# Moving the first two segments' decay products from VectorE to GpSimd, and reordering the start of a recurrence

**Profile.** The page is one execution under the profiler, slowest core; times in us unless marked ns, Lnnn a source line. Parts: engine busy times, 40 slices in busy tenths (PEclk is TensorE's granted clock), DMA queues, the critical chain, the costliest instruction groups (busy, mean ns, idle before and its releaser), DMA issues. The chain is left out here.

```text
span 1482.5 us, 40880 instructions
## 1 busy us (share of the span) xinstructions
PE 1294.8 (87%) x16814; PEld 1177.1 (79%) x16814; DVE 936.5 (63%) x1619; ACT 656.1 (44%) x1453; POOL 278.1 (19%) x238
## 2 busy tenths in 40 slices
PE   4468788787989873999999999999949999999998
PEld 3357576666767663999999999999938888888987
DVE  8969485784837007577887878878734444455433
ACT  3334343343543222366776766667613332333332
POOL 1015251432522211211111111111033022020000
PEclk9988787887889975799999999999979999999999
DMA  8572535536242302678777787788612011010000
GB/s 232 137 165 92 144 123 127 171 110 155 87 111 86 113 26 66 186 229 266 229 239 255 222 267 221 248 243 234 218 56 60 19 37 52 3 53 18 0 18 18
DMA packets 158556, 197.77 MB, mean 133 GB/s; under 512 B 62581, under 2 KB 117085, under 8 KB 158429
## 3 DMA queue, kind: packets, MB, share of 16 engines
q1 hardware_dynamic: 133492, 147.96, 33.5%
q10 hardware_dynamic: 19657, 29.90, 6.6%
q0 software_dynamic: 5280, 18.03, 4.3%
HBM read 171.53 MB, written 24.31 MB: 132 GB/s over the span
## 5 line engine op out<-in xcount | busy, mean ns | idle before, releaser
L347 DVE TENSOR_TENSOR prod<-Tl,Lt 128x1 f32<-128x1 f32 (+30 forms) x186 | 143.9, 774 | 59.5 <-DMA Lt<-lscr 53.4
L1295 DVE TENSOR_TENSOR gf<-psM,low 128x512 f32<-128x512 f32 x96 | 66.3, 691 | 181.2 <-ACT low L1333 169.5
L1333 ACT ACTIVATE low<-psM 128x512 f32<-128x512 f32 x96 | 57.5, 599 | 244.4 <-PE psM L1391 223.7
L1001 PE MATMUL psE<-w2h,hh 128*128 128x320 f32 x496 | 155.7, 314 | 0.0
L1003 PE MATMUL psE<-w2h,hl 128*128 128x320 f32 x496 | 153.3, 309 | 0.0
L1002 PE MATMUL psE<-w2l,hh 128*128 128x320 f32 x496 | 153.2, 309 | 0.0
L986 PE MATMUL psE<-xh,w1h 128*128 128x256 f32 x496 | 141.3, 285 | 1.9 <-DVE xh L835 1.9
L987 PE MATMUL psE<-xl,w1h 128*128 128x256 f32 x496 | 141.1, 284 | 0.0
L988 PE MATMUL psE<-xh,w1l 128*128 128x256 f32 x496 | 141.0, 284 | 0.0
L1088 POOL DMA_INDIRECT xs<-xrow,src x62 | 60.9, 983 | 409.5 <-PE psE L970 371.0
L835 DVE TENSOR_TENSOR w2l<-w2t,w2h 128x320 fp32r<-128x320 f32 x248 | 121.9, 492 | 17.5 <-ACT w2h L830 17.5
(11 more groups left out here) (184 smaller groups left out, 3125.3 us busy)
## 6 DMA issues: line engine op xcount, KB each, us to landing
w2t<-in_w_dram SPq DMA_DIRECT2D x31, 1280.0 KB, 6.8
w1t<-in_w_dram SPq DMA_DIRECT2D x31, 1024.0 KB, 8.7
w1t<-in_w_dram SPq DMA_DIRECT2D x62, 256.0 KB, 9.4
Vd<-in_vG_dram ACTq DMA_DIRECT2D x44, 320.0 KB, 5.3
ysort<-ys SPq DMA_DIRECT2D x31, 320.0 KB, 4.9
RV<-in_rvE_dram ACTq DMA_DIRECT2D x44, 208.0 KB
P<-in_wR_dram SPq DMA_DIRECT2D x24, 209.6 KB
U<-in_wE_dram SPq DMA_DIRECT2D x24, 209.6 KB
```

What stands on the lines that cost most here:

```text
L347: mark(nc.vector.tensor_tensor(prod[:, 0:t, 0:t], Tl[:, 0:t, CH - t:CH], Lt[:, t:t + 1, CH - t:CH].to_broadcast([128, t, t]), ALU.mult))
L1001: mm(o, hh[:, f, sl], w2h[:, f, :], start=(f == 0), stop=False)
```

**Old kernel.**

| | before |
|---|---|
| time, median of 3 (lowest to highest) | 1484.37 us (1483.76 to 1488.64) |
| profiled execution: time, span | 1484.37 us, 1482.5 us |
| VectorE busy, 0 to 26 / 26 to 48.5 / 48.5 to 82.1 us | 22.98 / 18.28 / 31.48 us |
| GpSimd busy in the same stretches | 3.73 / 4.16 / 0.72 us |
| TensorE busy in the same stretches | 4.22 / 17.44 / 10.80 us |
| product of 104x1024 on VectorE, on GpSimd (mean) | 1.22 us, 2.2 us |
| product of 104x512 (one of four of make_K) on VectorE, on GpSimd (mean) | 0.68 us, 1.47 us |

**Reference program.**

```python
state = zeros((B, H, D, D))
for t in range(S):                       # S = 768, D = 40
    y[:, :, t] = einsum('bhd,bhde->bhe', rt, state)
    Sa = einsum('bhde,bhe->bhd', state, at)
    state = state * wt[:, :, None, :] - einsum('bhd,bhe->bhde', Sa, bt) + einsum('bhd,bhe->bhde', vt, kt)
x = moe(y)      # top 2 of 8 experts, 320 -> 1024 -> 320
out = moe2(x)   # 320 -> 2048 -> 320, leaky relu
```

**Change tried.** The products of segments 0 and 1 (AT, BT, KT) go from VectorE to GpSimd, all but the two of BT of segment 0. VectorE starts the inverse of segment 0 right after the first scans; 24 of its 63 pieces (the two memsets, twelve products and eleven reductions) come ahead of `suffix(1)` and `prefix(1)`, the others behind. SyncE issues the loads of P, AT, BT and KT of segment 1 behind the transfers of LbS and Lt of segment 0; AT and BT of segment 1 were issued by ScalarE between its copies before. The loads of BT and AT of segment 0 change places, and `suffix(1)` waits for the whole of P instead of quarter by quarter.

```diff
--- before.py
+++ after.py
@@ -132,7 +132,7 @@
                 sp.wait_ge(q["v_U"], 4 * s)
                 sp.wait_ge(q["v_end"], s)
                 for h in range(4):
-                    sp.dma_start(P[:, 4 * h:4 * h + 4, :], wR[s][:, 4 * h:4 * h + 4, :]).then_inc(q["l_p" if s > 1 else f"l_p{h}"], 16)
+                    sp.dma_start(P[:, 4 * h:4 * h + 4, :], wR[s][:, 4 * h:4 * h + 4, :]).then_inc(q["l_p"], 16)
 
             def wide_a(s):
                 for c in range(4):
@@ -189,14 +189,16 @@
             for h in range(4):
                 sp.dma_start(P[:, 4 * h:4 * h + 4, :], wR[0][:, 4 * h:4 * h + 4, :]).then_inc(q[f"l_p{h}"], 16)
             decays(0)
+            wide_b(0)
             wide_a(0)
-            wide_b(0)
             wide_k(0)
             decays(1)
-            suffix_in(1)
             out_half(0, 0)
             out_half(0, 1)
             to_lanes(0)
+            suffix_in(1)
+            wide_a(1)
+            wide_b(1)
             wide_k(1)
             chunk(0)
             chunk(1)
@@ -268,10 +270,16 @@
                 t = Gpb[:, :, :, :].rearrange("p b h m -> p (b h) m")
                 tt(t, t, neg_m[:, :].rearrange("p (o t) -> p o t", o=1).to_broadcast([128, 8, 128]), ALU.mult).then_inc(q["g_gp"], 1)
 
+            make_A(0, 0)
+            make_A(0, 1)
+            make_K(0)
             pool.wait_ge(q["l_c"], 80)
             for c in range(4):
                 mask_lk(0, c)
-
+            for j in range(2):
+                make_A(1, j)
+                make_B(1, j)
+            make_K(1)
             def logits(s):
                 pool.wait_ge(q["a_row"], 4 * s + 4)
                 tt(LGh[:, :, :], LGp[:, :, 0:2, :].rearrange("p b h e -> p b (h e)"),
@@ -308,15 +316,14 @@
                 dve.wait_ge(q["v_dve"], chain[0])
 
             def suffix(s):
-                if s > 1:
-                    dve.wait_ge(q["l_p"], 64 * (s - 1))
                 if s:
+                    dve.wait_ge(q["l_p"], 64 * s)
                     dve.wait_ge(q["v_U"], 4 * s)
                 mark(nc.vector.memset(start[:, 0:NB * (SC + 1):SC + 1], 1.0))
                 need()
                 for h in range(4):
-                    if s < 2:
-                        dve.wait_ge(q[f"l_p{h}"], 16 * s + 16)
+                    if s == 0:
+                        dve.wait_ge(q[f"l_p{h}"], 16)
                     nc.vector.tensor_tensor_scan(flat(P[:, 4 * h:4 * h + 4, :]), flat(P[:, 4 * h:4 * h + 4, :]),
                                                  start[:, :], 0.0, ALU.mult, ALU.add).then_inc(q["v_P"], 1)
                 dve.wait_ge(q["v_P"], 4 * (s + 1))
@@ -375,40 +382,23 @@
             nc.vector.memset(ps[:, :, :], 0.0).then_inc(q["z_v"], 1)
             nc.vector.memset(start[:, :], 0.0).then_inc(q["z_v"], 1)
             dve.wait_ge(q["z_v"], 2)
-
-            def make_AB(s):
-                tt = nc.vector.tensor_tensor
-                for j in range(2):
-                    if j == 0:
-                        dve.wait_ge(q[f"l_a{s}"], 64)
-                        dve.wait_ge(q["v_U"], 4 * (s + 1))
-                    t = AT[:, s, 2 * j:2 * j + 2, :, :]
-                    tt(t, t, U[:, s, :, 64 * j:64 * j + 64].rearrange("p g (c t) -> p c g t", c=2), ALU.mult).then_inc(q["e_A"], 1)
-                    if j == 0:
-                        dve.wait_ge(q[f"l_b{s}"], 64)
-                    t = BT[:, s, 2 - 2 * j:4 - 2 * j, :, :]
-                    tt(t, t, P[:, :, 64 - 64 * j:128 - 64 * j].rearrange("p g (c t) -> p c g t", c=2), ALU.mult).then_inc(q["e_B"], 1)
-
-            def make_K(s):
-                dve.wait_ge(q[f"l_k{s}"], 64)
-                for c in range(4):
-                    t = KT[:, s, c, :, :].rearrange("p (h b) t -> p h b t", b=NB)
-                    i = nc.vector.tensor_tensor(t, t, P[:, :, CH * c:CH * c + CH].rearrange("p (b h) t -> p h b t", b=NB), ALU.mult)
-                i.then_inc(q["e_K"], 1)
-
             suffix(0)
+            prefix(0)
+            for j in range(2):
+                dve.wait_ge(q["l_b0"], 64)
+                t = BT[:, 0, 2 - 2 * j:4 - 2 * j, :, :]
+                nc.vector.tensor_tensor(t, t, P[:, :, 64 - 64 * j:128 - 64 * j].rearrange("p g (c t) -> p c g t", c=2),
+                                        ALU.mult).then_inc(q["e_B"], 1)
             nc.vector.memset(S0T[:, :, :, :], 0.0).then_inc(q["z_v"], 1)
-            prefix(0)
-            make_AB(0)
-            make_K(0)
             nc.vector.memset(xT[:, :, :, :], 0.0).then_inc(q["z_v"], 1)
             dve.wait_ge(q["z_v"], 4)
+            T = inverse(0)
+            for _ in range(24):
+                next(T)
             suffix(1)
             prefix(1)
-            make_AB(1)
-            for _ in inverse(0):
+            for _ in T:
                 pass
-            make_K(1)
             steps = {0: 14, 1: 12, 2: 18, 3: 64}
             for k in range(NK + 2):
                 s, c = slot(k)
@@ -490,12 +480,6 @@
             act.wait_ge(q["z_v"], 2)
             for c in range(4):
                 lb(0, c)
-                if c == 1:
-                    for i in range(4):
-                        act.dma_start(AT[:, 1, i, :, :], aE[1][:, i]).then_inc(q["l_a1"], 16)
-                if c == 3:
-                    for i in range(4):
-                        act.dma_start(BT[:, 1, i, :, :], bE[1][:, i]).then_inc(q["l_b1"], 16)
             for c in range(4):
                 lk(0, c)
             for c in range(4):
```

**Estimate beforehand.** The prediction took the end to hang on TensorE's first solve, behind VectorE's inverse. Earlier start -9.5, K off VectorE -1.5, scans +11.5 and stalls +8 gave +8.5 us, or 1493 us, between 1485 and 1499 in 8 cases of 10.

**Effect.** The edit cost 0.92% of the run time.

| | before | after |
|---|---|---|
| time, median of 12 each (lowest to highest) | 1480.50 us (1473.09 to 1488.64) | 1496.13 us (1490.92 to 1500.98) |
| ratio of the times, 95% interval | | 1.0092 (1.0070 to 1.0112) |
| profiled execution: time, span | 1484.37 us, 1482.5 us | 1499.73 us, 1497.9 us |
| first solve, second solve on TensorE (starts) | 91.83, 108.21 us | 103.80, 123.61 us |

The kernel became slower by 0.92%; on 1480.5 us that is 13.6 us. The second solve comes 15.4 us later in the trace, as much as the span grew. From the 24th solve, the last of the recurrence, to the end both executions take the same (946.7 and 946.4 us; 944.9 to 947.3 us in all ten profiled kernels).

What follows compares the result with a forecast made beforehand.

Steps and rivals of the forecast that it cites:

- That the end hangs on the first solve: First chunk of the recurrence: later stages are fixed work, so whatever shifts TensorE's first solve (91.83 us before) shifts the end.
- How much earlier the inverse starts: VectorE's inverse, before at 48.53 us: Lt in place at about 38 to 40 us, a gain of about 9 to 10.
- The scans inside the inverse: Segment 1's suffix and prefix, eight scans with reciprocals, now put into VectorE's inverse: about 11.5 us added.
- The stalls: GpSimd's products of segment 1 run while VectorE is in the inverse and hold it back: 8 us counted.
- a row of a later segment: Segment 2: a 128x225 product, 0.40 us alone, took 6.14 us while GpSimd's products of 2.3 us ran.
- GpSimd's A against VectorE's B of segment 0: Segment 0: GpSimd's A and K can hold back VectorE's B, at worst a few us more; VectorE has idle time there.
- K off VectorE: Between inverse and first solve: uncovers only about 1.5 us, since the solve then waits for blocks coming back through DRAM.
- The sum: Whole kernel: -9.5 - 1.5 + 11.5 + 8 = +8.5 us, or 1493 us.
- The way to the other side: Strongest case against: stalls cost 2 us, Lt lands by 36 us, early solve; 1481 us. Chance of faster: 0.08.
- Its third part: First solve in that case: TensorE, its grams done early, solves as soon as the blocks land, at about 88 us.

**Why the prediction was right.**

**The main cause.** The first solve waits for the inverse on VectorE, and the inverse ended 13.1 us later (95.2 us instead of 82.1), because two things were put beside or inside it: 10.8 us of scans of segment 1, and 7.8 us of stalls of its products while GpSimd made the products of segment 1. Against them stands a start that is only 5.3 us earlier. The kernel took 0.92% more, 13.6 us. Both parts are shown by runs: with the products left on VectorE and the new order alone the kernel was 0.38% slower (0.17 to 0.60), with the products on GpSimd and the old order 0.57% slower (0.27 to 0.86).

**How near the forecast was.** The mechanism was right: a later inverse, by scans and stalls, and a slower kernel. The size was less good than 1493 against 1496.13 us looks. The prediction had 8.5 us more than before, and 13.6 were measured; that the times lie only 3.1 us apart is in part luck, since the three runs that it started from had a median of 1484.37 us and the twelve of the result 1480.50.

**That the end hangs on the first solve.** This held roughly. The first solve moved by 12.0 us, the second by 15.4, the time by 13.6. When added matmuls pushed the first solve back by 27.2 us, the kernel took 26.5 us more. But it is not the first solve alone: with segment 1's products on GpSimd the first chunk takes 19.8 us instead of 16.1 to 16.6, so the second solve loses 3.2 to 3.7 us more than the first. In three pairs of kernels that differ only in who makes these products, the time differs by 7.3 to 10.8 us (each give or take about 5), the first solve by 1.6 to 4.2, the second by 4.8 to 7.9. Nor does the time follow the second solve to the microsecond: in the changed kernel with segment 1's products back on VectorE the second solve was 10.6 us late and the kernel only 2.8 us slower (-1.0 to 6.7). Between the second and the 24th solve the profiled executions of the kernels took from 417 to 431 us, at granted clocks that differ from one to the other, and that hides shifts of a few us. Why that kernel lost so little was not found.

**How much earlier the inverse starts: the term that was wrong.** The prediction had Lt, the inverse's input, in place at 38 to 40 us and a gain of 9.5 us; it was 43.2 us and 5.3. With the loads of segment 1 queued behind it, the way through DRAM did get shorter: from the last copy of LbS to asking for Lt passed 3.9 us instead of 6.9. But the copies of LbS ended 2.8 us later, because GpSimd's A of segment 0 began only at 20.84 us, when its load had landed, and took 4.31 us for two products (VectorE's took 1.23 us each, from 18.02 us on). So Lt was asked for at 37.58 us instead of 37.83: nothing gained. And from asking to use pass 5.6 us. Before, the last of Lt's four transfers was issued at 39.6 us and landed at 42.8 to 44.3 us; it was VectorE that took it up at 48.5, after work that it has to do anyway. With segment 0's products back on VectorE and the old order of their loads, the inverse still started only at 42.1 us. The start also differs from execution to execution, with the landing of that load: when GpSimd's A began at 18.26 us (in the kernel with 60 matmuls added on TensorE, whose beginning is the same), the inverse began at 40.6. From asking for Lt to the inverse it was 5.4 to 5.7 us in all seven executions where VectorE waited for it. The gain was thus 5.3 to 8.0 us, less than 9.5 each time. The row to read would have been the landing time of Lt's transfers (3.2 to 4.7 us from issue), added to their issue.

**The scans inside the inverse.** The prediction priced the suffix and prefix scans of segment 1 at 11.5 us; they took 10.8 (48.74 to 59.51 us).

**The stalls.** Predicted 8 us, measured 7.8. They are the time that the inverse's products lose beside GpSimd's; a row of a later segment, where a product of 0.40 us took 6.14 beside GpSimd, stood for them. The mechanism is the predicted one, the closeness of the size is in part luck: no sum led from that row to 8 us, and here no product lost 5.7 us. Four of them lost 1.4 to 1.9 us each beside A and B (6.3 us), four more 0.3 to 0.4 us each beside K (1.4 us). Four more products on GpSimd raised the stalls to 13.5 us, and without GpSimd's products each product of the inverse took its time alone again (0.39 us for 225 elements). The Trainium skill, SBUF — State Buffer, section "Who interferes with whom", states that a VectorE instruction with two SBUF inputs contends with a GpSimd instruction that reads SBUF, and that `tensor_reduce` never does on trn2. The trace agrees: the inverse's products are stretched from 0.40 to 1.87 us, its reductions stay at 0.39.

**GpSimd's A against VectorE's B of segment 0.** The prediction allowed a few us at worst. In the profiled execution they did not meet, and the two B took 2.34 us; where they met (A and K of segment 0 alone moved), the two B took 4.31 us.

**K off VectorE.** That make_K(1) no longer stands behind the inverse was priced at -1.5 us. From the end of the inverse to the first solve it was 9.7 us before and 8.6 after, so -1.2.

**The sum.** -5.3 - 1.2 + 10.8 + 7.8 = 12.1 us by the measured terms, and the first solve moved by 12.0. The predicted sum was 8.5 us. Of the 3.6 us between them 4.2 are the start; the other terms were off by -0.7 (scans), -0.2 (stalls) and +0.3 us (K).

**What the sum did not have.** TensorE sat idle for 18.7 us ahead of the first solve and ran the first chunk at 1.2 GHz, 3.4 us more than before; with them the second solve comes 15.4 us later. Before, TensorE had been idle for 22.6 us too, but K on VectorE released its last grams and transposes at 84.64 us, 7.2 us ahead of the solve, and the solve's matmuls ran at full speed (1.04 us instead of 1.94). Filling the gap with 60 matmuls brought back 1.5 us up to the second solve; the kernel stayed at 1.0093 (1.0056 to 1.0130), an interval too wide to show 1.5 us. That the 3.4 us are part of the 13.6 fits the three pairs above, but no run shows it by itself.

**The way to the other side** (faster, 1481 us) needed stalls of 2 us and Lt by 36 us. Neither came: 7.8 us, and 43.2 us. Its third part did: TensorE had its grams done early and waited for the blocks; its solve then ran at half its clock.

**What to carry to other kernels.**

Work moved to an engine that seems free is not free when it shares something with the critical one: the GpSimd products that took 7.4 us off VectorE (4.9 for A and B, 2.5 for K) cost its inverse 7.8 us. A chain is started earlier only if its input lands earlier, so add the landing time to the issue before counting a gain, and ask whether the engine was idle or merely doing work that it has to do anyway. Here the old order filled the wait for Lt with the scans; the new one left VectorE idle for 17.9 us and did the scans on the critical path. And look at what the moved work released before: an engine whose work is done early can sit idle right ahead of the critical step and begin it at a lower clock (1.94 us instead of 1.04 for the solve's matmuls here).

**What was not expected of the hardware.**

- A product on VectorE can miss more than one gap between GpSimd's instructions. Before, the product of 225 elements took 6.14 us, while three GpSimd products of 2.2 to 2.3 us ended; in all six kernels where the inverse of segment 0 met GpSimd's A and B of segment 1, each got in at the next gap (1.85 to 2.4 us). What decides it was not found.
- GpSimd is held back too when VectorE's instructions are long: in the kernel with only segment 0's A and K moved, two A on GpSimd took 5.88 us beside two B of VectorE, and in the changed kernel 4.31 us alone.
- After 18.7 us of idleness TensorE was granted 1.2 GHz for the whole first chunk (19.8 us, busy for 18.8 of them). Kept busy by 60 added matmuls until the solve at 101.1 us, it had its full clock there, and the grant fell afterwards (0.60 on average from 103.8 to 112 us). In the kernel before, after 22.6 us of idleness, the same matmuls were slow at 84.64 us (16 in 2.08 us) and fast at 92.80 (1.16 us). Why they stayed slow through the whole first chunk of the kernel after was not found.
